# Performer attention ahead of two gated MLP layers: merged sums and quotient for the later pairs, another order beside the gates

### What is the reference?

```python
def attention(q, k, v, omega):        # q, k, v: 4 batches, 8 heads, 576 tokens, 64; omega: 128 x 64
    def phi(x):                       # x is q or k times 64 ** -0.25
        h = einsum('bhsd,md->bhsm', x, omega) - sum(x * x, -1) / 2
        return exp(h - max(h, -1)) / sqrt(128)
    kv, z = einsum('bhsm,bhsd->bhmd', phi(k), v), sum(phi(k), 2)
    num = einsum('bhsm,bhmd->bhsd', phi(q), kv)
    den = einsum('bhsm,bhm->bhs', phi(q), z) + 1e-6
    return num / den                  # reshaped to x: 2304 tokens x 512

def layer1(x): h = x @ w_in;  return (h * clip(h + 3, 0, 6) / 6) @ w_out      # 512 -> 2048 -> 512
def layer2(x): h = x @ w_in2; return (h * sigmoid(1.702 * h)) @ w_out2
```

### What was edited?

For pairs 4 to 15, the state's columns of a head stand as numerator and ones side by side, so one matmul call gives both of a head, in the two partition halves of one bank (swapped for the second head). ScalarE then copies the numerator into X and the denominator aside, head by head, and VectorE multiplies in X. The waits of the next pair's projections go to these copies. For pairs 0 to 3 the sums over keys go to the bank of the tails' projection. Loads, statistics and the order of units around the gates are rearranged, and one weight block less is prepared on GpSimd at the start.

```diff
-    EARLY_J = 3
+    EARLY_J = 2
...
+        def by_columns(a):
+
+            return a < LEAD - 1
         def three(a):
 
-
-            return (att[1], att[0], att[2]) if a < LEAD and a % 2 else (att[2], att[0], att[1])
+            return (att[0], att[2], att[1]) if a < LEAD and a % 2 else (att[2], att[0], att[1])
 
         def proj_banks(a, u):
             if a < LEAD:
@@ -203,13 +207,20 @@
             return three(a)[h]
 
         def kv_bank(a):
-            return three(a)[2]
+            return banks[4] if a < LEAD - 1 else three(a)[2]
 
         def den_bank(a, half):
+            return three(a)[2 - half]
+        def num_bank(a, half):
             return three(a)[2 * half]
 
-        def num_bank(a, half):
-            return three(a)[1 - half]
+        def head_bank(a, half, h):
+            return three(a)[(2 * half + h) % 3]
+        def dens_to(a, half, h=1):
+            return 2 * a + half + 1 if by_columns(a) else 2 * (LEAD - 1) + 4 * (a - LEAD + 1) + 2 * half + h + 1
...
             def values(a):
-                if a < 2:
-                    sp.wait_ge(v_fixed, 5 * a + 5)
-                else:
-                    sp.wait_ge(kv_done, before_in_set(a) + 1)
+                sp.wait_ge(kv_done, before_in_set(a) + 1)
...
+            rows_of(0, KQ)
             sp.dma_start(omega2[0:D, :], omega_t).then_inc(load_omega, 16)
             sp.dma_start(omega2[D:P, :], omega_t).then_inc(load_omega, 16)
-            rows_of(0, KQ)
             cols(0, KK)
             rows_of(0, KK)
-            cols(1, KQ)
-            rows_of(1, KQ)
-            values(0)
-            cols(1, KK)
-            rows_of(1, KK)
-            values(1)
-            weights(0)
-            rows_of(2, KQ)
-            cols(2, KQ)
-            cols(2, KK)
-            rows_of(2, KK)
-            weights(1)
-            values(2)
-            rows_of(3, KQ)
-            cols(3, KQ)
-            cols(3, KK)
-            rows_of(3, KK)
-            weights(2)
-            values(3)
-            rows_of(4, KQ)
-            cols(4, KQ)
-            cols(4, KK)
-            rows_of(4, KK)
+            for kind in (KQ, KK):
+                cols(1, kind)
+                rows_of(1, kind)
+            for a in (2, 3, 4):
+                rows_of(a, KQ)
+                rows_of(a, KK)
+                weights(a - 2)
+                if a > 2:
+                    values(a - 1)
+                cols(a, KQ)
+                cols(a, KK)
             weights(3)
             values(4)
             rows_of(LEAD, KQ)
-            weights(4)
...
-                if a == LEAD - 1 and u == "tail" or a >= LEAD and u == "tail":
+                if a == LEAD - 1 and u == "tail":
                     pe.wait_ge(x_written, 2 * (a - 1) + 2)
+                elif a < LEAD and u == "tail":
+                    pe.wait_ge(tails_out, a)
+                elif a >= LEAD and u == "tail":
+                    pe.wait_ge(den_ready, dens_to(a - 1, 1, 1))
                 elif a >= LEAD and u == "q":
-                    pe.wait_ge(x_written, 2 * (a - 1) + 1)
-                    pe.wait_ge(den_ready, 2 * (a - 1) + 2)
+                    pe.wait_ge(den_ready, dens_to(a - 1, 1, 0))
                 elif a >= LEAD:
                     pe.wait_ge(exp_done, banks_to(a, "q", 1))
                 elif a > 0:
-                    pe.wait_ge(exp_done, banks_to(a - 1, u, 0 if u == "tail" else 1))
+                    pe.wait_ge(exp_done, banks_to(a - 1, u, 1))
...
-                if 0 < a < LEAD:
+                if a == LEAD - 1:
...
+                    if by_columns(a) and a > 0:
+                        pe.wait_ge(x_written, 2 * (a - 1) + 2)
                 else:
                     pe.wait_ge(tails_out, a + 1)
-                    pe.wait_ge(den_ready, 2 * a + 1)
-
-                for bank, first in ((den_bank(a, half), 2), (num_bank(a, half), 0)):
+                    pe.wait_ge(den_ready, dens_to(a, 0, 0))
+                tokens = slice(half * HALF, (half + 1) * HALF)
+                if by_columns(a):
+                    for bank, first in ((den_bank(a, half), 2), (num_bank(a, half), 0)):
+                        for h in range(2):
+                            last = nc.tensor.matmul(bank[h * D:(h + 1) * D, 0:HALF], state[:, first + h, :], q[:, h, tokens],
+                                                    start=True, stop=True)
+                        last.then_inc(nd_done, 1)
+                else:
                     for h in range(2):
-                        last = nc.tensor.matmul(bank[h * D:(h + 1) * D, 0:HALF], state[:, first + h, :],
-                                                q[:, h, half * HALF:(half + 1) * HALF], start=True, stop=True)
-                    last.then_inc(nd_done, 1)
+                        nc.tensor.matmul(head_bank(a, half, h)[:, 0:HALF], state[:, 2 * h:2 * h + 2, :].rearrange("p c d -> p (c d)"),
+                                         q[:, h, tokens], start=True, stop=True).then_inc(nd_done, 1)
...
+                numerator(a, 0)
                 if a + 1 < LEAD - 1:
                     projection(a + 1, "tail")
-                numerator(a, 0)
...
+            def quotient_part(a, half, h):
+                k, token = a % PPB, a // PPB * S + half * HALF
+                bank, d = head_bank(a, half, h), den_of(a, half)
+                act.wait_ge(nd_done, 4 * a + 2 * half + h + 1)
+                nc.scalar.activation(x_at(k, token, HALF, h * D, (h + 1) * D), bank[h * D:(h + 1) * D, 0:HALF], ACT.Copy)
+                nc.scalar.activation(d[h * D:(h + 1) * D, :], bank[(1 - h) * D:(2 - h) * D, 0:HALF], ACT.Copy,
+                                     bias=EPS).then_inc(den_ready, 1)
...
+            for a in (0, 1):
+                vn, loaded = vn_of(a), load_v[a]
+                act.wait_ge(v_fixed, 5 * a + 5)
+                nc.scalar.dma_start(vn[:, 0:ST, :, 0:D].rearrange("p t h d -> p (t h) d"),
+                                    v_n[a].rearrange("p (n d) -> p n d", d=D)).then_inc(loaded, 16)
+                nc.scalar.dma_start(vn[0:D, ST, 0, 0:D], v_tail[a][:, 0:D]).then_inc(loaded, 16)
+                nc.scalar.dma_start(vn[D:P, ST, 1, 0:D], v_tail[a][:, D:2 * D]).then_inc(loaded, 16)
...
-            attend(LEAD - 1, "q")
-            attend(LEAD - 2, "nd0")
+            exps_of(LEAD - 1, "q")
+            denominators(LEAD - 2, 0)
             act.wait_ge(x_written, 2 * (PPB - 1))
             split(0, (2,))
-            attend(LEAD - 2, "nd1")
-            attend(LEAD - 1, "k")
+            denominators(LEAD - 2, 1)
             act.wait_ge(x_written, 2 * PPB)
             split(0, (3,))
             for n in range(2 * L2):
-                ends = n % J == J - 1 and n < 2 * L2 - 1
-                for a, what in slot_units(2 * n - 1):
-                    attend(a, what, (0,))
+                former, now = slot_units(2 * n - 1), slot_units(2 * n)
+                for a, what in former:
+                    if what in ("q", "k"):
+                        exps(a, what, 0)
+                    else:
+                        attend(a, what)
                 gate(n)
-                if ends:
+                for a, what in former:
+                    if what in ("q", "k"):
+                        exps(a, what, 1)
+                for a, what in now:
+                    if what == "nd1":
+                        attend(a, what)
+                if n == 0:
+                    exps(LEAD - 1, "k", 0)
+                if n % J == J - 1 and n < 2 * L2 - 1:
                     next_chunk(n)
-                else:
-                    for a, what in slot_units(2 * n - 1):
-                        attend(a, what, (1,))
                 high(n)
-                if ends:
-                    for a, what in slot_units(2 * n - 1):
-                        attend(a, what, (1,))
-                for a, what in slot_units(2 * n):
-                    attend(a, what)
+                if n == 0:
+                    exps(LEAD - 1, "k", 1)
+                for a, what in now:
+                    if what != "nd1":
...
+                if by_columns(a):
+                    ones, values = state[:, 2:4, :], state[:, 0:2, :]
+                else:
+                    ones, values = state[:, 1:3, :], state[:, 0:4:3, :]
+                nc.vector.tensor_copy(ones, sums[:, :, D:D + 1].to_broadcast([P, 2, D]))
+                nc.vector.tensor_copy(values, sums[:, :, 0:D]).then_inc(state_ready, 1)
...
+                dve.wait_ge(den_ready, dens_to(a, half))
                 nc.vector.reciprocal(d, d).then_inc(recip_done, 1)
                 dve.wait_ge(nd_done, 4 * a + 2 * half + 2)
                 dve.wait_ge(recip_done, 2 * a + half + 1)
-                nc.vector.tensor_tensor(x, num_bank(a, half)[:, 0:HALF], d, ALU.mult).then_inc(x_written, 1)
+                num = num_bank(a, half)[:, 0:HALF] if by_columns(a) else x
+                nc.vector.tensor_tensor(x, num, d, ALU.mult).then_inc(x_written, 1)
...
```

(88 more changed lines are left out.)

### What did one profiled run look like?

One profiled execution on the slowest core, in us unless ns is written; L12 is line 12 of the kernel. 1 busy time (PEld: TensorE's weight loads), 2 busy tenths in 40 slices (PEclk: granted clock), 3 DMA queues, 4 the chain that ended last, 5 costly groups with the idle time before them and its releaser, 6 DMA issues.

```text
span 983.9 us, 13002 instructions
## 1 busy us (share of the span) xinstructions
PE 947.3 (96%) x5168; PEld 770.9 (78%) x5168; DVE 400.8 (41%) x710; ACT 348.3 (35%) x794; POOL 172.0 (17%) x196
## 2 busy tenths in 40 slices
PE   7789999899999999999999999999999999999998
PEld 5566777677777776778888988888888888888898
DVE  6965545543554455434223342223223222422332
ACT  5554454423332433233223662223223222322222
POOL 5815544112121212000000771000000000000000
PEclk9979999999999999999999999999999999999999
DMA  8513342112120212001000540001000100100010
GB/s 257 166 53 111 108 126 64 55 25 61 38 60 25 61 37 61 13 1 43 1 1 1 158 144 1 1 1 44 0 1 1 43 1 1 43 1 1 1 44 22
DMA packets 40733, 46.00 MB, mean 47 GB/s; under 512 B 21600, under 2 KB 22240, under 8 KB 40672
## 3 DMA queue, kind: packets, MB, share of 16 engines
q1 hardware_dynamic: 40528, 44.87, 15.0%
q10 hardware_dynamic: 144, 0.29, 0.1%
HBM read 40.44 MB, written 4.72 MB: 46 GB/s over the span
## 4 chain that ended last, share of the span: by engine, by line
PE 89%; DVE 6%; issue 2%; ACT 1%; SPq 1%; DMA 0%; POOL 0%; DVEq 0%; ACTq 0%
PE acc L529 13%; PE acc L530 13%; PE acc L531 13%; PE hid L508 10%; PE hid L510 10%; PE hid L509 10%; PE att L508 3%; PE att L510 3%; PE att L509 3%; PE att L462 3%; PE att L477 3%; PE att L435 2%; DVE k_phi L765 2%; PE att L448 1%; DVE k_phi_b L765 1%
## 5 line engine op out<-in xcount | busy, mean ns | idle before, releaser
L529 PE MATMUL acc<-g_hi,w_out_hi 128*128 128x512 f32 (+1 forms) x640 | 240.7, 376 | 1.0 <-DVE g_lo L795 0.6
L530 PE MATMUL acc<-g_lo,w_out_hi 128*128 128x512 f32 (+1 forms) x640 | 236.1, 369 | 0.0
L531 PE MATMUL acc<-g_hi,w_out_lo 128*128 128x512 f32 (+1 forms) x640 | 235.8, 368 | 0.0
L508 PE MATMUL hid<-x_hi,w_in_hi 128*128 128x512 f32 (+1 forms) x480 | 183.0, 381 | 2.9 <-DVE x_lo L780 2.9
L510 PE MATMUL hid<-x_hi,w_in_lo 128*128 128x512 f32 (+1 forms) x480 | 177.8, 370 | 0.0
L509 PE MATMUL hid<-x_lo,w_in_hi 128*128 128x512 f32 (+1 forms) x480 | 177.7, 370 | 0.0
L529 PEld LDWEIGHTS acc<-g_hi,w_out_hi 128*128 128x128 f32 x640 | 120.7, 189 | 27.9 <-issue 7.9
L788 DVE SCALAR_TENSOR_TENSOR R<-R,hid 128x512 f32<-128x512 f32 (+1 forms) x80 | 50.7, 634 | 224.5 <-ACT R L638 224.5
L795 DVE TENSOR_TENSOR g_lo<-R,g_hi 128x512 fp32r<-128x512 f32 (+1 forms) x160 | 106.8, 668 | 85.8 <-ACT g_hi L647 85.3
L531 PEld LDWEIGHTS acc<-g_hi,w_out_lo 128*128 128x128 f32 x640 | 120.6, 189 | 20.7
L530 PEld LDWEIGHTS acc<-g_lo,w_out_hi 128*128 128x128 f32 x640 | 120.8, 189 | 18.4
(11 more groups left out here) (118 smaller groups left out, 1018.6 us busy)
## 6 DMA issues: line engine op xcount, KB each, us to landing
X<-w_in SPq DMA_DIRECT2D x16, 256.0 KB, 2.7
X<-w_out SPq DMA_DIRECT2D x16, 256.0 KB, 2.9
out_t<-X SPq DMA_DIRECT2D x16, 256.0 KB, 2.4
rows<-q_n SPq DMA_DIRECT2D x14, 288.0 KB, 3.0
k_cols<-k_t SPq DMA_DIRECT2D x14, 288.0 KB, 3.8
q_cols<-q_t SPq DMA_DIRECT2D x13, 288.0 KB, 3.2
v_rows<-v_n SPq DMA_DIRECT2D x14, 256.0 KB, 3.4
rows<-k_n SPq DMA_DIRECT2D x11, 288.0 KB, 3.0
```

The source lines that it names most:

```text
L508: nc.tensor.matmul(bank, w_hi[0][:, at], x_hi[:, k, 0:t], start=(k == 0), stop=False)
L529: nc.tensor.matmul(bank, w_hi[1][:, at], g_hi[:, g, 0:t], start=(s == 0), stop=False)
L530: nc.tensor.matmul(bank, w_hi[1][:, at], g_lo[:, g, 0:t], start=False, stop=False)
L531: last = nc.tensor.matmul(bank, w_lo[1][:, at], g_hi[:, g, 0:t], start=False, stop=(s == J - 1))
```

### How long did it take before?

| what | value |
| --- | --- |
| device time, median of 3 runs | 987.89 us (986.9 to 988.18) |
| the profiled execution: device time / span | 985.81 / 983.9 us |
| PE, DVE, ACT, POOL busy | 947.3, 400.8, 348.3, 172.0 us |
| DVE busy from 20 to 40, from 40 to 60 us | 18.26, 18.04 us |
| granted TensorE clock, 0-20, 20-40, 40-60, 60-80 us | 1.00, 0.91, 0.83, 0.91 |
| chain that ended last: PE / DVE / issue / ACT | 89 / 6 / 2 / 1 % |

### Did it help?

The kernel now needs 3.1% less time.

The changed kernel takes 957.2 us (median of 4 runs, 955.61 to 959.62) against 988.03 us (986.9 to 990.65) for the kernel before in the same comparison: ratio 0.9686, 95% interval 0.9658 to 0.9714. The profiled executions span 957.8 and 983.9 us; that is 26.1 us of the 30.8, because the one of before was the quickest of its kernel and the one of after the slowest of its own.

A forecast was written before the change was run, and what follows sets the result against it. The prediction took TensorE (PE) to bound the kernel from 60 us on, and VectorE the first 60 us. Its terms: 987.9 - 13.4 - 12 - 3.5 - 5 + 2 = 956 us, 949 to 967 in 8 of 10.

The forecast's parts named there:

- 13.4 by merging: Sums of twelve later pairs on PE: four instructions a half instead of eight, each as long as before, 24 x 0.56 us saved.
- 15.5 by waits that end: PE waits in later pairs: 12 us before new pairs' query projections, 3.5 us of key projections behind query exponentials at chunk ends.
- 2 for new ones: Allowance of 2 us added for new waits, with slack seen for ScalarE's extra copies and quotients ahead of a gating product.
- The 5 us forecast for the start: Start: transposes of pairs 1 to 3 stop waiting, loads go earlier, key statistics leave the first hidden block's path; 5 us saved.
- after the change it waits for ScalarE's copies alone, 12 us go: New pair's query projection on PE: waits for early ScalarE copies, not VectorE's first-half product; 12 of 12.8 us go.
- The key projections at chunk ends (3.5 us): Key projections' waits behind query exponentials at chunk ends go, since the exponentials move ahead of the split; 3.5 us saved.
- The way to slower: Copies (1.6 us) and quotient (2.4 us) before gates delay gated blocks, 48 us against 34 saved: 1002 us; slower 0.03.

### Why was the prediction right in its sum and wrong in a step?

The forecast was 956 us, 949 to 967; measured were 957.2. The sum held, two of its steps did not. From MLP block 2 to block 56, the stage of the twelve later pairs, 26.9 us were forecast to go (13.4 by merging, 15.5 by waits that end, less 2 for new ones) and 25.1 us went: merging gave 5.2 us less than forecast, the rest 3.4 us more, by another mechanism than the one named. The 5 us forecast for the start do not show in the traces. That the total came within 1.2 us is partly luck.

**The main cause.** The kernel got faster mainly because VectorE's quotients (a reciprocal and a product for each half of a pair) no longer stand between the end of a pair and the row maxima of the next query. Putting only VectorE's order back into the changed kernel gave 988.16 us, no gain left; moving only the first half's reciprocal and product ahead of the gated block in the kernel before gave 973.7 us, a gain of 14.7. In the stage of the twelve pairs the traces took 415.3 us before, 399.9 with that one quotient moved, 398.5 with everything changed but the merging, and 390.2 in the changed kernel. So 15.4 of the 25.1 us belong to the order of the first half's quotient and 8.2 to merging, which pays only once that order is right.

**The step that failed: "after the change it waits for ScalarE's copies alone, 12 us go".** The prediction laid the wait before the query projection to the product that freed its bank, and took the copies as what removes it. The first part is right: the projection started 0.1 us after the product, and with the copies it never waited again. But removing that wait with copies won nothing. With copies and merged sums and the old order of VectorE, eleven key projections waited 20.0 us for the query exponentials instead. The next wait lay close behind: in the kernel before, those exponentials ended 0.9 us ahead of the key projection, with PE held up by 1.17 us. A bank freed at no cost could thus have won at most 0.9 us a pair, some 10 us (an estimate; no run frees it alone), and the copies that free it make the way to the exponentials 0.85 us longer, which uses that up. The prediction treated the change of VectorE's order only as a cost ahead of a gating product, and allowed 2 us for it. It was what paid.

**The key projections at chunk ends (3.5 us).** They fell to 0.9 us. The prediction laid that to exponentials moved ahead of the split. Moving one quotient alone, without that reordering, had already brought them to 1.8 us, so about half of it belongs to VectorE's order.

**A mis-sized term: merging, 13.4 us forecast, 8.2 us measured.** I divided the 1.12 us of eight matmul instructions of 64 weight columns by eight and took one of 128 columns to cost the same, 0.14 us. But the 64-column instructions start two at a time, 7 ns apart, with mostly 0.24 us to the next two, and 128-column instructions follow each other in 0.24 us as well. From the first start to the last the sums of a half took 0.79 us before and 0.73 us after. What went is mainly time at the edges of the group: a half went from 1.32 to 0.97 us, not to half. With the sums back in column halves and ScalarE copying whole banks, all else as changed, the kernel took 967.43 us, and its middle stage 8.2 us longer. Over half of the tokens the merged half cost 0.48 us less, so it is streaming and not the weight load that it pays for.

**The start: 5 us forecast, nothing shown.** The first gate stood at 64.75 us before and at 64.68 us after. What was predicted did go: the transposes' 4.3 us of waiting for the product. But omega came later (first projection at 6.50 us, not 4.00), and the tails' projection, which now shares its bank with the key sums, stands behind the first half's sums in PE's order; VectorE then waited for it twice, 2.0 us in all, and PE's sums waited 5.1 us for the state where it had been 0.6 us. The medians moved by 30.8 us and the traces by 26.1; where the other 4.7 us lie no trace shows. The profiled execution of before was the quickest of its kernel and the one of after the slowest of its own, so it may be scatter. The start is the likely place, because the same start code reached its first gate anywhere from 62.15 to 69.83 us, but that is argued and not shown.

**The way to slower** (copies and quotients ahead of the gates push them past PE's slack, 4 us a pair) did not come. From 100 to 500 us PE is busy in every one of the changed kernel's 400 us. Copies ahead of the high part do delay it, 2.18 us after the gate's start instead of 1.35, but with the maxima early, the exponentials still end 1.8 us before they are needed.

### What carries over to other kernels?

When an engine's wait has a named releaser, look for the second chain that ends just behind it before counting the wait as a gain: here 0.9 us of slack stood behind 1.17 us of wait, and the means of ending the wait cost 0.85 us of that slack. On an engine with much idle time, order is worth more than work: put what nobody waits for soon (a quotient) into the idle time ahead, and never between a producer and the consumer that frees a bank. Before dividing a group's time by its instructions, look at their single starts: some may run side by side. A shorter instruction stream on the bounding engine pays only while no chain through other engines is as long as the stream.

### What did the runs show of the hardware?

An fp32 matmul call over 288 tokens is two matmul instructions. With 128 weight columns one follows the other in 0.242 us, over 144 tokens in 0.122 us. So the time is proportional to tokens: 144 fewer took 0.48 us off two calls, 1.67 ns a token and call, which is four steps of the full clock of 2.4 GHz.

With 64 weight columns the instructions start two at a time, in each of the 24 halves: 7 ns apart with the two heads' calls alternating between the column halves, 13 ns apart with a head's two calls in a row. The steps from one two to the next are 0.29, 0.24 and 0.24 us. Four calls of 64 columns take 1.32 us and two of 128 columns 0.97 us, but from first to last start it is 0.79 against 0.73 us. Most of the difference lies after the last instruction, where the next matmul of the MLP starts 0.34 us later and not 0.03.

The Trainium skill (TensorE: Matmul & The Clock Gate, "Part 3: Packing small matmuls — row/col tiling") says that matmuls at different tile positions of the array run concurrently. The trace agrees: the 64-column instructions start two at a time, 7 ns apart. Alternating the column halves was not needed for it: with a head's two calls in a row a half took 1.79 us against 1.78 us.
